# Attention with cluster masks, one core: the cluster stage in the context banks, its small tasks at other steps, and the low part of q on GpSimd

### Which function is being tuned?

```python
# q, k, v: (2, 8, 768, 64); centroids: (8, 16, 64)
q_assign = np.argmax(np.einsum('bhsd,hcd->bhsc', q_n, c_n), axis=-1)   # rows scaled to length 1
k_assign = np.argmax(np.einsum('bhsd,hcd->bhsc', k_n, c_n), axis=-1)
mask = q_assign[:, :, :, None] == k_assign[:, :, None, :]
scores = np.where(mask, scale * np.matmul(q, k.transpose(0, 1, 3, 2)), -1e9)
attn = softmax(scores)                    # row maximum subtracted, sum + 1e-9
x = np.matmul(attn, v)                    # then heads side by side: (1536, 512)
x = softplus(x @ w_in) @ w_out            # first MLP, 512 -> 2048 -> 512
h = x @ w_in2
return (P(h) / (Q(h) + 1e-6)) @ w_out2    # second MLP, P and Q polynomials of h
```

### What was edited?

The cluster scores and their turned form move from bank_t to bank_o[:, 1] (steps 0 and 1), the turned one-hot rows to bank_o[:, 0] (step 7), in three transposes of 128 columns. The copy of the turned scores to SBUF falls away, VectorE reads them in PSUM. The one-hot rows have another layout, so that placing them takes four small DMAs for a head in place of two. The low part of q is computed on GpSimd: q is scaled in place behind step 4, and the subtraction stands behind the division of step 7; the low part of k stands behind that of step 6. Other small tasks move to other steps, and in odd and even steps the copies and the exponential or reciprocal stand in a different order.

```diff
 DENOM = 1.0 + 1e-6
-PLACED = 16 * 7
+PLACED = 16 * 9
 YLAG = 3
...
-        clT = sb(att, "clT", [4 * C, S], F32R)
-        mask_scale = sb(att, "mask_scale", [4 * C, 1])
-        mask_bias = sb(att, "mask_bias", [4 * C, 1])
+        clT = sb(att, "clT", [P, HALF], F32R)
+        mask_scale = sb(att, "mask_scale", [P, 1])
+        mask_bias = sb(att, "mask_bias", [P, 1])
         cen_sb = sb(att, "cen_sb", [P, D])
...
                 for i, op in enumerate((q_op, k_op)):
-                    row = (2 * i + h) * C
-                    sp.dma_start(op[D:D + C, h, 1].bitcast(F32), clT[row:row + C].bitcast(F32)).then_inc(placed[h], 16)
+                    tokens = op[D:D + C, h, 1].bitcast(F32).rearrange("r (m o n) -> r m o n", o=2, n=P)
+                    for odd in range(2):
+                        row = (4 * odd + 2 * i + h) * C
+                        sp.dma_start(tokens[:, :, odd], clT[row:row + C].bitcast(F32).rearrange(
+                            "r (m n) -> r m n", n=P)).then_inc(placed[h], 16)
...
+            def low_q(g, part):
+                if part == 0:
+                    pool.wait_ge(split_hi, 2 * g + 1)
+                    pool.wait_ge(cl_scored, g + 1)
+                    pool.tensor_scalar(raw_q[:], raw_q[:], SCALE, 1.0, ALU.mult, ALU.mult).then_inc(q_scaled, 1)
+                if part == 1:
+                    pool.wait_ge(q_scaled, g)
+                    pool.tensor_tensor(q_lo[:], raw_q[:], q_hi[:].bitcast(F32), ALU.subtract).then_inc(split_lo_q, 1)
...
             def att_step(g, t, ahead=True):
+                scale_probs(g, t)
                 if ahead and t == 2:
                     set_centroids(g + 2)
-                if ahead and t == 5:
+                if ahead and t == 6:
                     low_k(g + 1)
-                if t in (2, 3):
-                    low_of_piece(2 * g + t - 2, t - 2)
-                scale_probs(g, t)
+                if t in (2, 8):
+                    low_of_piece(2 * g + t // 8, t // 8)
+                if ahead and t in (4, 7):
+                    low_q(g + 1, t // 7)
...
-            def high_parts(g):
+            def high_q(g):
                 act.wait_ge(raw_loaded, 32 * (g + 1))
...
+            def high_k(g):
+                act.wait_ge(raw_loaded, 32 * (g + 1))
                 act.activation(k_hi[:], raw_k[:], ACT.Copy).then_inc(split_hi, 1)
...
                 if not isinstance(g, int) or g > 0:
-                    act.wait_ge(cl_read, g)
-                act.activation(cl_sc[:], bank_t[:, 0, 0:HALF], ACT.Copy).then_inc(cl_copied, 1)
-            def copy_back(g):
-                act.wait_ge(cl_back, g + 1)
-                act.activation(cl_sc[:], bank_t[:, 0, 0:HALF], ACT.Copy).then_inc(cl_there, 1)
+                    act.wait_ge(cl_back, g)
+                act.activation(cl_sc[:], bank_o[:, 1, 0:HALF], ACT.Copy).then_inc(cl_copied, 1)
...
-            def att_step(g, t, first=False, scores=True, ahead=True):
-                if ahead and t == 2:
+            def att_step(g, t, first=False, ahead=True):
+                odd = t % 2 == 1
+                if odd and not (first and t < LAG):
+                    copy_turned(g, t - LAG)
+                exps(g, t)
+                if ahead and t == 0:
                     copy_scores(g + 1)
-                if ahead and t == 3:
-                    copy_back(g + 1)
-                if ahead and t == TC:
+                if t in (2, 8):
+                    high_piece(2 * g + t // 8, t // 8, g + 1)
+                if not first and t in (3, 9):
+                    context_hi(g - 1, t // 9)
+                if ahead and t == 4:
+                    high_q(g + 1)
+                if ahead and t == 6:
+                    high_k(g + 1)
+                if ahead and t == 7:
                     mask_rows(g + 1)
-                turn_first = first or not 0 < t < 7
-                if scores and not turn_first:
-                    exps(g, t)
-                if not (first and t < LAG):
+                if not odd and not (first and t < LAG):
                     copy_turned(g, t - LAG)
-                if scores and turn_first:
-                    exps(g, t)
-                if scores and t in (1, 2):
-                    high_piece(2 * g + t - 1, t - 1, g + 1)
-                if not first and t in (4, 10):
-                    context_hi(g - 1, t // 10)
-                if ahead and t == 3:
-                    high_parts(g + 1)
-            high_parts(0)
+            high_q(0)
+            high_k(0)
             act.wait_ge(consts_made, 1)
             copy_scores(0)
-            copy_back(0)
             mask_rows(0)
...
+            dve.sem_inc(ctx_lo, 4)
             dve.wait_ge(cen_root, 1)
...
                 dve.wait_ge(split_hi, 2 * g + 1)
-                if not isinstance(g, int) or g > 0:
-                    dve.wait_ge(placed[0], PLACED * g)
-                    dve.wait_ge(placed[1], PLACED * g)
                 dve.scalar_tensor_tensor(out=q_lo[:], in0=raw_q[:], scalar=SCALE, in1=q_hi[:].bitcast(F32),
...
             groups = lambda ap: ap.unsqueeze(2).broadcast_to([P, 4 * QT, C])
-            scores = cl_sc[:].rearrange("p (n c) -> p n c", c=C)
+            scores = bank_o[:, 1, 0:HALF].rearrange("p (n c) -> p n c", c=C)
...
                 if part == 0:
-                    dve.wait_ge(cl_there, g + 1)
+                    dve.wait_ge(cl_back, g + 1)
                     dve.tensor_reduce(cl_max[:], scores, AX_X, ALU.max).then_inc(cl_chain, 1)
...
                                       ALU.mult).then_inc(cl_chain, 1)
+                if part == 2:
                     dve.wait_ge(cl_chain, 3 * g + 2)
                     dve.tensor_reduce(cl_first[:], cl_is[:], AX_X, ALU.max).then_inc(cl_chain, 1)
-                if part == 2:
+                if part == 3:
                     dve.wait_ge(cl_chain, 3 * g + 3)
...
-            def att_step(g, t, first=False, scores=True, ahead=True):
+            def att_step(g, t, first=False, ahead=True):
                 late = not (first and t < 1)
-                if scores:
-                    row_max(g, t)
+                odd = t % 2 == 1
+                row_max(g, t)
                 if late:
                     guard(g, t - 1)
-                if ahead and 3 <= t <= 5:
-                    find_cluster(g + 1, t - 3)
-                if not (first and t < LAG):
+                if odd and not (first and t < LAG):
                     copy_turned(g, t - LAG)
...
                     inverse(g, t - 1)
-                if not first and t in (5, 11):
-                    context_lo(g - 1, t // 11)
-                if ahead and t == LOW:
-                    low_q(g + 1)
+                if ahead and t == 2:
+                    find_cluster(g + 1, 0)
+                if ahead and t == 3:
+                    find_cluster(g + 1, 1)
+                if ahead and t == 5:
+                    find_cluster(g + 1, 2)
+                if ahead and t == 6:
+                    find_cluster(g + 1, 3)
+                if not first and t in (4, 10):
+                    context_lo(g - 1, t // 10)
+                if not odd and not (first and t < LAG):
+                    copy_turned(g, t - LAG)
             low_q(0)
-            for part in range(3):
+            for part in range(4):
                 find_cluster(0, part)
...
                 pe.wait_ge(cen_now_set, g + 1)
+                if not isinstance(g, int) or g > 2:
+                    pe.wait_ge(ctx_lo, 4 * g - 4)
                 for odd in range(2):
...
                         tokens = raw[:].rearrange("p (m o n) -> p m o n", o=2, n=P)[:, :, odd]
-                        last = pe.matmul(bank_t[row:row + 2 * C, 0, 0:HALF].rearrange("p (m n) -> p m n", n=P),
+                        last = pe.matmul(bank_o[row:row + 2 * C, 1, 0:HALF].rearrange("p (m n) -> p m n", n=P),
                                          cen_now[:], tokens, start=True, stop=True)
...
                 for m in range(QT // 2):
-                    last = pe.transpose(bank_t[:, 0, m * P:(m + 1) * P], cl_sc[:, m * P:(m + 1) * P], ident[:])
+                    last = pe.transpose(bank_o[:, 1, m * P:(m + 1) * P], cl_sc[:, m * P:(m + 1) * P], ident[:])
                 last.then_inc(cl_back, 1)
...
                 pe.wait_ge(cl_found, g + 1)
-                for t in range(QT):
-                    to = bank_t[0:4 * C, t // 3, (t % 3) * P:(t % 3 + 1) * P]
-                    one = cl_one[:, 4 * t:4 * t + 4, :].rearrange("p n c -> p (n c)")
-                    if t == 0:
-                        pe.matmul(to, one, ident[:], start=True, stop=True)
-                    else:
-                        last = pe.transpose(to, one, ident[:])
+                if not isinstance(g, int) or g > 1:
+                    pe.wait_ge(ctx_lo, 4 * g - 2)
+                for m in range(QT // 2):
+                    one = cl_one[:, 8 * m:8 * m + 8, :].rearrange("p n c -> p (n c)")
```

(51 more changed lines are left out.)

### Where does the old version spend its time?

How to read it: one execution, slowest core, us unless ns; L and a number is a source line. 1 busy time by engine, 2 the same in 40 slices (tenths; PEclk the granted TensorE clock), 3 DMA queues, 4 the chain that set the end, 5 groups by cost and what they waited for, 6 DMA issues and landing times.

```text
span 865.7 us, 13910 instructions
## 1 busy us (share of the span) xinstructions
PE 791.0 (91%) x4369; PEld 668.0 (77%) x4369; DVE 622.9 (72%) x1111; ACT 483.5 (56%) x973; POOL 336.4 (39%) x348
## 2 busy tenths in 40 slices
PE   3898798798899999999999999989989998998996
PEld 1665565565566899999999999968878877887884
DVE  2778778778877663433433455599999999999997
ACT  2776676676676433433433433556666665666663
POOL 1544544534544680000000156754444444444442
PEclk9999999999999999999999999999999999999999
DMA  7457266275271230000000044300010000000000
GB/s 184 90 150 175 59 161 153 61 180 132 66 161 59 61 110 1 2 1 1 0 0 0 25 133 126 82 1 1 0 38 1 2 0 36 0 0 36 0 0 36
DMA packets 24466, 50.27 MB, mean 58 GB/s; under 512 B 3952, under 2 KB 6000, under 8 KB 24432
## 3 DMA queue, kind: packets, MB, share of 16 engines
q1 hardware_dynamic: 24432, 49.86, 22.6%
HBM read 26.25 MB, written 3.15 MB: 34 GB/s over the span
## 4 chain that ended last, share of the span: by engine, by line
PE 49%; DVE 35%; issue 11%; ACT 3%; DVEq 1%; DMA 0%; ACTq 0%; SPq 0%; POOL 0%
PE bank_s L1018 16%; PE bank_t L992 8%; PE bank_o L992 8%; DVE g_hi L812 7%; PE bank_o L923 6%; PE bank_t L909 5%; PE bank_s L896 5%; DVE el_q L805 5%; DVE el_q L793 5%; DVE el_q L809 5%; DVE el_q L802 4%; DVE neg_max L661 3%; DVE g_lo L814 2%; DVE q_lo L634 2%; PE bank_t L866 1%
## 5 line engine op out<-in xcount | busy, mean ns | idle before, releaser
L335 POOL TENSOR_SCALAR probs<-probs,row_inv 128x768 f32<-128x768 f32 x96 | 87.5, 912 | 147.4 <-DVE row_inv L674 146.9
L401 POOL TENSOR_TENSOR el_u<-el_u,el_h 128x384 f32<-128x384 f32 x64 | 67.1, 1048 | 151.0 <-ACT el_w L571 151.0
L909 PEld LDWEIGHTS bank_t<-ident,probs 128*128 128x128 f32 x576 | 64.4, 142 | 53.6 <-issue 30.7
L1018 PE MATMUL bank_s<-wout_hi,g_hi 128*128 128x512 f32 x192 | 82.4, 429 | 24.0 <-DVE g_lo L814 16.9
L463 ACT ACTIVATE probs<-bank_s,neg_max 128x768 f32<-128x768 f32 x96 | 86.2, 898 | 30.3 <-DVE neg_max L661 29.1
L661 DVE TENSOR_REDUCE neg_max<-bank_s 128x1 f32<-128x768 f32 x96 | 91.2, 950 | 13.9 <-PE bank_s L896 11.2
L909 PE MATMUL bank_t<-ident,probs 128*128 128x128 f32 x576 | 83.3, 281 | 18.9 <-ACT probsT L474 13.5
L896 PE MATMUL bank_s<-k_op,q_op 80*128 80x384 f32 (+1 forms) x384 | 94.3, 369 | 4.8 <-DMA k_op<-clT 3.9
L381 POOL TENSOR_TENSOR win_lo<-stage,win_hi 128x512 fp32r<-128x512 f32 x16 | 21.3, 1331 | 191.9 <-DVE win_hi L759 191.9
L681 DVE COPY probsT<-bank_t 128x384 f32<-128x384 f32 x96 | 52.9, 551 | 53.0 <-PE bank_t L909 52.8
L1018 PE MATMUL bank_s<-g_hi,wout_hi 128*128 128x384 f32 x256 | 86.0, 336 | 0.0
(11 more groups left out here) (108 smaller groups left out, 1841.2 us busy)
## 6 DMA issues: line engine op xcount, KB each, us to landing
stage<-in_w SPq DMA_DIRECT2D x32, 256.0 KB, 4.1
stage<-in_m SPq DMA_DIRECT2D x32, 256.0 KB, 2.7
q_op<-q_hi SPq DMA_DIRECT2D x16, 384.0 KB, 4.0
k_op<-k_hi SPq DMA_DIRECT2D x32, 192.0 KB, 4.4
raw_q<-in_qT SPq DMA_DIRECT2D x8, 384.0 KB, 3.2
raw_k<-in_kT SPq DMA_DIRECT2D x8, 384.0 KB, 3.9
v_sb<-in_v SPq DMA_DIRECT2D x16, 192.0 KB, 2.6
q_op<-q_lo SPq DMA_DIRECT2D x16, 192.0 KB, 4.2
```

Source lines behind the costliest of these rows:

```text
L335: pool.tensor_scalar(probs[:, t % 4], probs[:, t % 4], row_inv[:, t % 4:t % 4 + 1], 1.0, ALU.mult, ALU.mult).then_inc(normed, 1)
L401: pool.tensor_tensor(u, u, h2, ALU.mult).then_inc(r_num, 1)
L909: last = pe.transpose(bank_t[:, i, j * P:(j + 1) * P], probs[:, t % 4, k:k + P], ident[:])
L1018: last = pe.matmul(to, l, r, start=(f == 0 and n == 0), stop=(f == FT - 1 and n == 2))
```

### How long did it take before?

| what | value |
|---|---|
| time, median of 3 runs | 869.69 us (869.35 to 870.59) |
| the profiled execution | 867.5 us, its span 865.7 us |
| PE, DVE, ACT, POOL busy from 60 to 110 us | 42.72, 40.19, 33.25, 23.83 us of 50 |
| granted TensorE clock, 60 to 260 us | 1.00 |
| division of the probabilities on GpSimd (L335), mean | 912 ns |
| DMA from issue to landing, clT into k_op, median | 3.1 us |
| PE waiting from 20 to 330 us at the cluster scores, the turned clusters, and the transposes behind the copy back (L866, L883, L909 behind L443) | 7.0, 5.3 and 4.3 us |

### What was expected?

No engine full before, pairs paced by TensorE's cluster-copy waits and VectorE's low part of q; after, late placement makes TensorE stand: 7.1 - 0.5 - 3.6 = +3.0 us a pair, times seven +21, less 0.7: 889 us, range 872 to 904.

### Did it help?

Change in run time: +4.6%.

The changed kernel takes 909.97 us (median of 4 runs, 907.96 to 910.21), the kernel before 869.52 us beside it: a ratio of 1.0458, 95% interval 1.044 to 1.0476, 40.5 us slower. The forecast was 889 us, 872 to 904: the direction held, the time lies above the range.

What follows compares the result with a forecast made beforehand.

Steps and rivals of the forecast that it cites:

- 6.9 us to the low part: GpSimd, from step 8's row maximum at 106.76 through guard, reciprocal, division and subtraction: low part of q done at 111.0, not 102.76.
- 5.9 + 1.6 of issues: Placement DMAs: last issue 5.9 us after the low parts, as before, plus 1.6 us for two more issues.
- 3.1 to land: Last placement DMA lands 3.1 us after its issue, so at 121.6, 7.1 us behind 114.55, with TensorE standing.
- 0.5 and 3.6: Taken off each pair: about 0.5 us from a row maximum no longer starting late, 3.6 us from freed VectorE work and TensorE waits.
- the saving: VectorE's 2.38 us and most TensorE cluster-stage waits, 2.6 us a pair, fall away; 3.6 of these 5.0 us counted.
- 869.7 + 21 - 0.7: Whole kernel: +3.0 us a pair, times seven +21 us, less 0.7 us for the copy saved in the start.
- one difference from 33.5 us: Pair length: 33.5 us before, changed by 7.1 - 0.5 - 3.6 = +3.0 us, taken seven times.
- The added issues: Placement: two more DMA issues add 1.6 us; the case for the other side had small issues take half their time.
- The rivals: Experiments' other causes of the loss: cluster stage in bank_o or new copy order; DMA engine load; GpSimd as such; no chances given.

### Why the forecast had the direction and not the size

**The main cause.** The change made the kernel 40.5 us slower (869.5 to 910.0 us) because the low part of q, moved from VectorE at step 5 to GpSimd behind the division of step 7, is the last input of the next pair's placement, and the SyncE queue waits for it before it issues any of that placement's nine DMAs. TensorE then stands 6.7 us before the first scores of every new pair (46.9 us in seven stands; before, that wait did not occur after the start). With that one move made alone in the old kernel, it took 923.0 us; with the rest of the change kept and only seven of the nine DMAs issued ahead of the wait for the low parts, it took 856.0 us.

**What the forecast had right.** It followed the placement from the row maximum of step 7 to the next pair's scores of step 0 as 6.9 us to the low part, 5.9 + 1.6 of issues and 3.1 to land, 17.5 us in all; the trace has 17.2 (118.10 to 135.27). Within it two errors cancel, and that part of the agreement is luck: GpSimd is a step behind, since k's low part (1.83 us) stands ahead of the division of step 7, so that the low part of q is done after 7.6 us; the issues take 7.5 us as forecast, but the last of them lands after 1.9 us and not 3.1. The rest of the forecast pair, from the scores of step 0 to the row maximum of step 7, was 23.1 us less 0.5 and 3.6, so 19.0. The changed kernel needs 21.6; with the same work and no half clock (seven of the nine DMAs issued ahead of the wait, 856.0 us) it is 19.3, so the saving was right too. The sum, 869.7 + 21 - 0.7, is 890 where the forecast says 889; nothing hangs on it.

**The term that was missing: the clock behind the stand.** The step that failed is the price of the work behind the stand: the forecast let TensorE stand about 7 us in every pair and then took, for what follows, the durations of a TensorE that never stands. After 6.7 us without work its granted clock was 0.57 over 5.5 us, and the scores, v products and cluster scores took 1.64 + 2.76 + 0.92 = 5.32 us; behind a stand filled with spare matmuls, at 1.00, they took 0.96 + 1.44 + 0.85 = 3.25. Over the pairs 1 to 6 the half clock is 21.6 less 19.3, so 2.3 us. So a pair took 38.7 us and not 36.5: 2.2 us x 7 = 15 us of the miss. With spare matmuls in the stand the kernel took 899.5 us, 10.5 us less, the clock at 1.00; that is less than 15 because this kernel then waits 8.5 us in seven times for raw k. In its part 1 the page "TensorE: Matmul & The Clock Gate" of the Trainium skill says that the clock is gated down by default and that activity releases it; this trace agrees, with 0.54 to 0.68 behind the stands and 1.00 from 60 to 260 us of the kernel before.

**The term that was mis-sized: the first pair.** The forecast multiplied one difference from 33.5 us by seven. The first pair has no product with v before step 10 and took only 28.5 us before: 20.3 to the row maximum of step 7 and 8.2 from there. After, it takes 38.8 us like the others, 21.6 and 17.2, with a stretch of low clock of its own (granted 0.57 from 34 to 42 us, 0.79 there before). That is 10.3 us in place of 3, and 5.0 of them come from the shorter base (28.5 for 33.5). Base and clock together, 5 + 15, make 20 of the 21 us between 889 and 910. That the base came out as 5 and the clock as 15 is a sum over the trace; the base has no run of its own.

**The added issues.** Their price was taken as 1.6 us a pair. With two of the four left out (and with them a part of the cluster rows) the kernel took 903.4 us, 6.5 us less, so 0.9 a pair: the queue was done 1.6 us earlier, and the last transfer took 0.8 us longer to land. They are not the main cause.

**The rivals.** The cluster stage in the context banks and the spread tasks are not the loss but a gain: with q's low part behind step 4 and the DMAs reordered, the kernel takes 860.1 us without them and 844.9 with them, 14 to 15 us less. The load of the DMA engines as such is not the cause either: the same transfers in another order took 856.0 us. Nor is GpSimd as an engine: with q's low part there, but behind step 4, the kernel took 879.9 us, with the DMAs reordered as well 844.9 us, and with q's low part on VectorE and the same order 853.6 us. What was not separated is the cluster stage's new banks from the new order of copies in odd and even steps; both are in those 14 to 15 us.

### What carries over to other kernels?

When a task moves to an idle engine, ask who waits for its result and in what order that waiter works, not only what the old engine gets back: here 2.4 us a pair taken off a busy engine, by that move alone, made the pair 7.7 us longer (33.5 to 41.2). A queue that waits for its last input before it sends its first transfer turns every microsecond of delay into a stand once its slack is used up; send what is ready first, which alone was worth 54 us here (and nothing in the kernel before, 871.6 us, where the placement had slack). And if the sum leaves TensorE standing for several microseconds in every round, price the work behind the stand from rows at the lower clock, and take each round's own length as its base.

### What did the runs show of the hardware?

The subtraction of q's low part on VectorE took a mean of 2388 ns from 60 to 260 us of the kernel before, where GpSimd had started on k's low part 0.24 us earlier, and 1439 ns in the changed kernel with q's low part back on VectorE, where GpSimd had started on a division 0.28 us earlier:

```profile
L634 DVE SCALAR_TENSOR_TENSOR q_lo<-raw_q,q_hi 128x768 fp32r<-128x768 f32 x6 | 14.3, 2388 | 0.2
```

```profile
L642 DVE SCALAR_TENSOR_TENSOR q_lo<-raw_q,q_hi 128x768 fp32r<-128x768 f32 x6 | 8.6, 1439 | 0.0
```

GpSimd's own subtraction took 1814 and 1835 ns, so where GpSimd starts first, VectorE pays. In the first pair of the kernel before the order is the other way round: VectorE starts on q's low part first and takes 0.93 us, and the division that GpSimd starts 0.17 us later takes 1.53 us in place of its usual 0.91:

```profile
34.16 0.93 DVE L634 SCALAR_TENSOR_TENSOR q_lo<-raw_q,q_hi 128x768 fp32r<-128x768 f32 x1
34.33 1.53 POOL L335 TENSOR_SCALAR probs<-probs,row_inv 128x768 f32<-128x768 f32 x1 [1.04 <-DVE row_inv L674]
```

The "GPSIMD Engine Reference" of the Trainium skill lists in its specifications that GpSimd's SBUF interfaces are shared with VectorE, with contention against VectorE instructions of two SBUF inputs, and these rows agree. In all three cases the one that starts second takes nearly as long as what is left of the other and its own 0.9 us together: 1.57 + 0.93 = 2.50 and 0.63 + 0.93 = 1.56 us for VectorE, with 2.38 and 1.44 measured, and 0.76 + 0.91 = 1.67 us for GpSimd, with 1.53 measured. Read so, an estimate, the 2.4 us that the move freed on VectorE were 0.9 us of work and 1.5 of waiting for GpSimd; no run changed the overlap alone.
